# Attention and two MLP layers in one kernel: the first batch's values summed on TensorE, and a new order of work at the start

**Profiler page.** The page is one execution under the profiler, slowest core; times in us unless marked ns, Lnnn a source line. Parts: engine busy times, 40 slices in busy tenths (PEclk is TensorE's granted clock), DMA queues, the critical chain, the costliest instruction groups (busy, mean ns, idle before and its releaser), DMA issues.

```text
span 1694.1 us, 17954 instructions
## 1 busy us (share of the span) xinstructions
PE 1677.0 (99%) x7684; PEld 1393.9 (82%) x7684; DVE 733.5 (43%) x1214; ACT 518.0 (31%) x913; POOL 187.3 (11%) x157
## 2 busy tenths in 40 slices
PE   6999999999999999999999999999999999999999
PEld 4888888888888888888888888888888888888887
DVE  6655655565555656455443323232232323232322
ACT  4533333333333333322343222222222222222222
POOL 5721102020111103001043000000000000000000
PEclk9999999999999999999999999999999999999999
DMA  9103020110302011010223010101010101010000
GB/s 341 66 1 115 0 88 28 50 66 1 115 0 88 29 50 38 0 50 1 75 100 124 1 50 0 50 0 50 0 50 0 50 1 50 0 50 1 25 1 25
DMA packets 28879, 77.69 MB, mean 46 GB/s; under 512 B 1408, under 2 KB 1408, under 8 KB 26752
## 3 DMA queue, kind: packets, MB, share of 16 engines
q1 hardware_dynamic: 28800, 76.55, 12.8%
HBM read 57.67 MB, written 18.87 MB: 45 GB/s over the span
## 4 chain that ended last, share of the span: by engine, by line
PE 98%; DMA 1%; POOL 0%; DVE 0%; ACT 0%; SPq 0%; issue 0%; POOLq 0%
PE acc_ps L466 46%; PE h_ps L458 33%; PE att_ps L458 7%; PE score_ps L458 6%; PE score_ps L509 1%; PE att_ps L488 1%; PE score_ps L488 1%; PE att_ps L500 1%; DMA v_raw<-v 1%; PE att_ps L509 0%; PE acc_ps L585 0%; PE score_ps L510 0%; POOL v_raw L402 0%; PE score_ps L500 0%; PE att_ps L510 0%; DVE probT_lo L854 0%
## 5 line engine op out<-in xcount | busy, mean ns | idle before, releaser
L466 PE MATMUL acc_ps<-g_hi,wout_hi 128*128 128x512 f32 x1152 | 449.7, 390 | 0.0
L466 PE MATMUL acc_ps<-g_hi,wout_lo 128*128 128x512 f32 x1152 | 448.8, 390 | 0.0
L466 PE MATMUL acc_ps<-g_lo,wout_hi 128*128 128x512 f32 x1152 | 448.7, 390 | 0.0
L458 PE MATMUL h_ps<-x_hi,win_hi 128*128 128x512 f32 x828 | 328.9, 397 | 0.0
L458 PE MATMUL h_ps<-x_hi,win_lo 128*128 128x512 f32 x828 | 323.2, 390 | 0.0
L458 PE MATMUL h_ps<-x_lo,win_hi 128*128 128x512 f32 x828 | 322.8, 390 | 0.0
L779 DVE TENSOR_TENSOR h_ps<-h_ps,bent 128x512 f32<-128x512 f32 x207 | 144.9, 700 | 295.6 <-ACT bent L627 208.7
L466 PEld LDWEIGHTS acc_ps<-g_hi,wout_lo 128*128 128x128 f32 x1152 | 216.4, 188 | 44.9
L466 PEld LDWEIGHTS acc_ps<-g_lo,wout_hi 128*128 128x128 f32 x1152 | 216.4, 188 | 44.4
L466 PEld LDWEIGHTS acc_ps<-g_hi,wout_hi 128*128 128x128 f32 x1152 | 216.4, 188 | 44.3
L768 DVE TENSOR_TENSOR g_lo<-h_ps,g_hi 128x512 fp32r<-128x512 f32 x207 | 142.9, 690 | 124.5 <-ACT g_hi L631 124.5
(11 more groups left out here) (127 smaller groups left out, 1478.5 us busy)
## 6 DMA issues: line engine op xcount, KB each, us to landing
stage<-kT SPq DMA_DIRECT2D x16, 576.0 KB, 4.7
x2T_scratch<-out_sb SPq DMA_DIRECT2D x9, 1024.0 KB, 4.2
x_lo<-x2T_scratch SPq DMA_DIRECT2D x9, 1024.0 KB, 7.3
win_raw<-w_in SPq DMA_DIRECT2D x8, 1024.0 KB, 8.8
wout_raw<-w_out SPq DMA_DIRECT2D x8, 1024.0 KB, 10.3
q_sb<-qT SPq DMA_DIRECT2D x8, 1024.0 KB, 4.9
yT<-out_sb SPq DMA_DIRECT2D x8, 1024.0 KB, 5.1
stage<-v SPq DMA_DIRECT2D x7, 1024.0 KB, 5.2
```

The costliest lines, as they stand in the source:

```text
L458: last = nc.tensor.matmul(h_bank(j, layer), w[:, c, j * P:(j + 1) * P], x_[:, c, :], start=(c == 0 and i == 0), stop=(c == KT - 1 and i == 2))
L466: last = nc.tensor.matmul(acc_ps[:, m, :], w[:, j, m * P:(m + 1) * P], g[:, j % GRING, :], start=(j == 0 and i == 0), stop=(j == FT - 1 an ...
```

**Starting point.**

| | us |
|---|---|
| median of 3 runs | 1693.8 (1693.38 to 1695.77) |
| time of the profiled execution | 1695.83 |
| its span | 1694.1 |
| TensorE busy | 1677.0 (99%) |
| VectorE busy | 733.5 (43%) |
| ScalarE busy | 518.0 (31%) |
| GpSimd busy | 187.3 (11%) |

**Task.**

```python
# q, k, v: (8, 8, 576, 64) float32
k_p = k.reshape(B, H, Sp, 8, D).mean(axis=3)
v_p = v.reshape(B, H, Sp, 8, D).mean(axis=3)
scores = scale * q @ k_p.T ; scores -= max(scores) ; attn = exp(scores)
attn = attn / (sum(attn) + 1e-09)
x = (attn @ v_p), as (4608, 512)
h = x @ w_in1                                   # (512, 2048)
g = where(h >= 1, h, where(h <= -1, 0, (h + 1) ** 2 / 4))
x = g @ w_out1                                  # (2048, 512)
h = x @ w_in2 ; g = h - tanh(h) ; y = g @ w_out2
```

**Patch.** For the first batch, GpSimd no longer sums the values. TensorE does it, with eight float32 matmuls against the identity that accumulate in PSUM for the main rows (`FIRST_V`) and eight for the tails (`FIRST_TAILS`), between the scores and the idle products; ScalarE and VectorE round and split them out of PSUM. Six idle products are put ahead of the scores, and those between the tails go from eight to four. VectorE takes the softmax chunk by chunk instead of one unit ahead, and its splits of the tails come after the last reciprocals. q of block 0 comes in three loads ahead of the values instead of two around them. The first two pieces of the weights are rounded and split in two halves each, and the second of them (w_out) is rounded after the last mix instead of after the third turn. Turns 3 and 4 are issued before the first mix. The rest of the diff renumbers the semaphores of the values in the later batches.

```diff
-            half_q = PAIRS * T // 2
-            sp.dma_start(q_flat[:, 0:half_q], qT[0, :, 0:half_q]).then_inc(q_first_loaded, 16)
+            for c in range(2):
+                words = slice(c * PAIRS * P, (c + 1) * PAIRS * P)
+                sp.dma_start(q_flat[:, words], qT[0, :, words]).then_inc(q_part_loaded[c], 16)
+            sp.dma_start(q_flat[:, 2 * PAIRS * P:], qT[0, :, 2 * PAIRS * P:]).then_inc(q_loaded, 16)
             load_v_main(0)
-            sp.dma_start(q_flat[:, half_q:], qT[0, :, half_q:]).then_inc(q_loaded, 16)
             load_v_tails(0)
...
             pool.wait_ge(own_filled, OWN_STEPS)
-            halve_v(0)
+            def split_first_w(i, h):
+                pool.wait_ge([first_w_hi, w_hi_done][h], i + 1)
+                nc.gpsimd.tensor_tensor(w_half(w_lo(i), i, h), w_half(w_raw(i), i, h), w_half(w_hi(i), i, h).bitcast(F32),
+                                        ALU.subtract).then_inc([first_w_split, w_split][h], 1)
+
             for c in range(len(chunks(0))):
                 normalise(0, c)
-            for i in range(6):
+            for i in range(2):
+                for h in range(2):
+                    split_first_w(i, h)
+            for i in range(2, 6):
                 split_w(1, i)
...
+            def idle_products(bank, count):
+
+                for _ in range(count):
+                    nc.tensor.matmul(bank, ident[:], k_diag[:, 1].rearrange("p a k -> p (a k)")[:, 0:T], start=True, stop=True)
+
+            def sum_values(tiles, bank):
+                raw = v_raw(0).rearrange("p (i o d) -> p i o d", i=VTILES, o=POOL)
+                for o in range(POOL):
+                    last = nc.tensor.matmul(bank, ident[:], raw[:, tiles, o, :], start=(o == 0), stop=(o == POOL - 1))
+                return last
+
+            pe.wait_ge(ident_done, 1)
+            pe.wait_ge(zeroed, 1)
+            idle_products(att_ps, 6)
             for k in range(GROUPS * len(chunks(0))):
                 scores(0, k)
...
-            pe.wait_ge(ident_done, 1)
-            pe.wait_ge(shift_done, 4)
-            for c in range(len(chunks(0)) - 1):
+            pe.wait_ge(v_loaded, 16)
+
+            pe.wait_ge(shift_done, 1)
+            sum_values(slice(0, PAIRS), FIRST_V).then_inc(first_v_summed, 1)
+            pe.wait_ge(v_tail_loaded, 16)
+
+            pe.wait_ge(shift_done, 6)
+            sum_values(slice(PAIRS, VTILES), FIRST_TAILS).then_inc(first_tails_summed, 1)
+            for c in range(1, len(chunks(0)) - 1):
                 pe.wait_ge(tail_done, c + 1)
-                idle_products()
+                idle_products(sums[0], 2)
+
+            pe.wait_ge(shift_done, GROUPS * before(1))
             pe.wait_ge(tail_done, before(1))
             turn(0, TAIL_TURN, att_ps)
             pe.wait_ge(norm_done, before(1))
             turn(0, 1, sums[3])
             turn(0, 2, h0)
-            idle_products()
-            pe.wait_ge(v_split, 2)
+            turn(0, 3, h1)
+            turn(0, 4, sums[0])
+
+            pe.wait_ge(first_v_split, 1)
             mix(0, 0, score_ps)
-            turn(0, 3, h1)
             mix(0, 1, sums[1])
-            turn(0, 4, sums[0])
+            pe.wait_ge(v_split, 1)
             mix(0, 2, sums[2])
             mix(0, 3, att_ps)
-            pe.wait_ge(w_split, 1)
+            pe.wait_ge(first_w_split, 1)
             for j in range(LAG):
+                if j == WCH // 2:
+                    pe.wait_ge(w_split, 1)
                 first_product(j, 1, first=(j == 0))
...
+            def round_first_v():
+                act.wait_ge(first_v_summed, 1)
+                act.wait_ge(own_filled, OWN_STEPS)
+                for e in range(2):
+                    last = nc.scalar.mul(v_hi[:, 0, :, e * DH:(e + 1) * DH], FIRST_V, own[:, e:e + 1])
+                last.then_inc(first_v_hi, 1)
...
             place_k(0, 0)
             place_k(0, 1)
-            for c in range(len(chunks(0))):
+            for c in range(3):
                 for g in range(GROUPS):
                     exponent(0, c, g)
-                if c == 2:
-                    act.wait_ge(v_summed, 1)
-
-                    act.wait_ge(shift_done, 1)
-                    nc.scalar.copy(v_sums(0), v_sum[:])
-                    act.wait_ge(own_filled, OWN_STEPS)
-                    round_v(0, [0])
-            round_v(0, [1])
-            round_w(1, 0)
+            round_first_v()
+            exponent(0, 3, 0)
+            round_first_tails([0])
+            exponent(0, 3, 1)
+            round_first_tails([1, 2, 3])
             for i, bank in enumerate([att_ps, acc_ps[:, 3], h_ps[:, 0]]):
                 round_turn(0, i, bank)
-            round_w(1, 1)
+            round_first_w(0, 0)
+            round_first_w(0, 1)
+
+            act.wait_ge(mixed, 1)
             round_turn(0, 3, h_ps[:, 1])
             round_x1(0, 0, score_ps)
+            act.wait_ge(mixed, 2)
             round_turn(0, 4, acc_ps[:, 0])
             round_x1(0, 1, acc_ps[:, 1])
             round_x1(0, 2, acc_ps[:, 2])
             round_x1(0, 3, att_ps)
+            round_first_w(1, 0)
+            round_first_w(1, 1)
             bend(0, 0, 1)
...
-            units = [(c, g) for c in range(len(chunks(0))) for g in range(GROUPS)]
-            find_max(0, *units[0])
-            for k in range(1, len(units)):
-                find_max(0, *units[k])
-                shift(0, *units[k - 1])
-                if k >= 4 and k % 2 == 0:
-                    sum_rows(0, k // 2 - 2)
-                if k >= 5 and k % 2 == 1:
-                    add_eps(0, k // 2 - 2)
-                if k >= 6 and k % 2 == 0:
-                    invert(0, k // 2 - 3)
-            shift(0, *units[-1])
+            find_max(0, 0, 0)
+            find_max(0, 0, 1)
+            shift(0, 0, 0)
+            shift(0, 0, 1)
+            find_max(0, 1, 0)
+            shift(0, 1, 0)
+            sum_rows(0, 0)
+            add_eps(0, 0)
+            find_max(0, 1, 1)
+            invert(0, 0)
+            shift(0, 1, 1)
...
             invert(0, 2)
+            shift(0, 3, 1)
             dve.wait_ge(own_filled, OWN_STEPS)
-            split_v(0, 0)
+            split_first_v(0)
             sum_rows(0, 3)
             add_eps(0, 3)
+            split_first_v(1)
             invert(0, 3)
-            split_v(0, 1)
+            split_first_tails([0, 1], first_v_split)
+            split_first_tails([2, 3], v_split)
```

More of the change, by code:

```diff
@@ L161, in build @@
         q_loaded = sem("q_loaded")
-        q_first_loaded = sem("q_first_loaded")
+        q_part_loaded = [sem("q_part_loaded_0"), sem("q_part_loaded_1")]
         w_loaded = [sem(f"w_loaded_{i}") for i in range(NW)]
@@ L168, in build @@
         w_split = sem("w_split")
+        first_w_hi = sem("first_w_hi")
+        first_w_split = sem("first_w_split")
         zeroed = sem("zeroed")
@@ L177, in build @@
         v_summed = sem("v_summed")
+        first_v_summed = sem("first_v_summed")
+        first_tails_summed = sem("first_tails_summed")
+        first_v_hi = sem("first_v_hi")
+        first_v_split = sem("first_v_split")
         v_hi_done = sem("v_hi_done")
@@ L221, in pair_of @@
             return i - 1
-        def v_sums(b):
-            return score_ps[:, 0:VTILES * DH].rearrange("p (i d) -> p i d", i=VTILES) if b == 0 else v_sum
+        FIRST_V = score_ps[:, 0:PAIRS * DH].rearrange("p (i d) -> p i d", i=PAIRS)
+        FIRST_TAILS = acc_ps[:, 2, 0:2 * DH].rearrange("p (i d) -> p i d", i=2)
         def w_dram(layer, i):
@@ L247, in w_lo, with w_half @@
             return w_piece(i, win_lo, wout_lo)
+        def w_half(piece, i, h):
+            if i % 2 == 0:
+                return piece[:, :, h * WCOLS // 2:(h + 1) * WCOLS // 2]
+            return piece[:, h * WCH // 2:(h + 1) * WCH // 2, :]
         OWN_STEPS = 7 + 2 * (P // GROUP)
@@ L334, in _ @@
                 if n + 1 < BATCH:
-                    sp.wait_ge(v_summed, n + 1)
+                    sp.wait_ge(v_summed, n)
                     load_k(n + 1)
@@ L392, in halve_v @@
             def halve_v(b):
-                if b > 0:
-                    pool.wait_ge(v_split, 2 * b)
+                if b > 1:
+                    pool.wait_ge(v_split, b)
                 raw = v_raw(b).rearrange("p (i e) -> p i e", i=VTILES)
@@ L400, in halve_v @@
                         if level > 0:
-                            pool.wait_ge(v_halved, 4 * b + 2 * part + 1)
+                            pool.wait_ge(v_halved, 4 * (b - 1) + 2 * part + 1)
                         nc.gpsimd.tensor_tensor(raw[:, tiles, 0:w], raw[:, tiles, 0:w], raw[:, tiles, w:2 * w],
                                                 ALU.add).then_inc(v_halved, 1)
-                    pool.wait_ge(v_halved, 4 * b + 2 * part + 2)
+                    pool.wait_ge(v_halved, 4 * (b - 1) + 2 * part + 2)
                     last = nc.gpsimd.tensor_tensor(v_sum[:, tiles], raw[:, tiles, 0:DH], raw[:, tiles, DH:2 * DH], ALU.add)
@@ L472, in scores @@
```

(120 more changed lines are left out.)

**Estimate beforehand.** TensorE bounds the kernel (1677.0 of 1694.1 us); 3.0 us at the first turn plus 0.5 behind it make 3.5, some tenths perhaps lost: 3.3 off 1693.8 gives 1690.5 us, range 1688.6 to 1693.2.

**Effect.**

| | before | after |
|---|---|---|
| median of 18 runs, us | 1695.38 (1693.38 to 1697.03) | 1692.06 (1691.18 to 1692.68) |
| profiled execution: time, us | 1695.83 | 1691.3 |
| its span, us | 1694.1 | 1689.6 |

What follows compares the result with a forecast made beforehand.

Steps and rivals of the forecast that it cites:

- the first turn: Start of the kernel, on TensorE: the first turn starts near 23.1 us instead of 26.07, 3.0 us earlier.
- the early idle products: Ahead of the scores: they warm TensorE up, ending near 9.2 us; scores begin then instead of at 8.70, but run faster.
- the order of the weights: Behind the first turn: ScalarE rounds turn 3 before the second weights (1.92 us at 28.40), giving mix 2 another 0.5 us.
- the level it started from: Whole kernel: 3.3 us taken off a time before of 1693.8 us, giving 1690.5 us.
- The rival of the forecast: Scores and sums: TensorE's clock low again, sums 7 us, first turn after 27 us, time about 1697.5; slower 0.08.
- the idle products of before held the first turn past the tails: Start of the kernel before: idle products hold TensorE until 26.07 us, past GpSimd's last tails at 23.70.

**Why the prediction was right in its direction and size, and where its steps missed.**

The forecast was 1690.5 us (1688.6 to 1693.2), 3.3 us off the 1693.8 us of three runs, just inside the 0.2%. Measured were 1692.06 us against 1695.38, 3.3 us less, with an interval whose middle is at 0.2%.

**The main cause.** Moving the sums of the first batch's values from GpSimd to TensorE is what makes the kernel faster. With the sums put back on GpSimd and everything else as after, the kernel takes 1697.8 us: 5.75 us over after, and 2.3 over the kernel before timed beside it (1695.5). Two things make up the 5.75 us. With GpSimd summing but TensorE kept busy by ten more idle products it takes 1695.7 us. So 3.7 us are GpSimd's lateness: its last tails end at 25.68 us in that trace instead of 21.59, since its six additions stand ahead of its normalising. The other 2.1 us are the clock: where TensorE stands without work its granted clock falls to 0.50, and eight idle pieces take 6.22 us instead of 3.44. The forecast had both: GpSimd normalising only after its sums, and idle products that run at a low clock after TensorE has stood idle.

The Trainium skill, page "TensorE: Matmul & The Clock Gate", section "What's actually happening", has the engine's clock at two levels, 1.2 GHz when idle before and 2.4 GHz when busy. The traces agree: a piece of an idle product (one of the two records that each shows) takes 0.85 us at the one and 0.43 at the other, and the 0.56 to 0.59 of a window of the kernel before holds some of both (by single microseconds from 19 to 23 us the granted clock reads 0.68, 0.50, 0.50 and 0.61).

How much of the 3.3 us is clock can be estimated from the executions of before. Four of 31 have a mean granted clock of 1.000, and take 1693.6 us in the median, some 1.5 over after; the other 27 have 0.999 or less. So about half of the gain is clock that the kernel before loses in most executions. That is an estimate, and no run shows it by itself.

**The rest of the change, without the sums, costs 2.3 us.** The forecast said that loading all of q ahead of the values lands these 1.3 us later. GpSimd took them up at 11.41 us before and at 13.03 with its sums put back behind the new loads, and its last tails then end at 25.22 us instead of 23.70. In the kernel after this delay is nearly hidden: TensorE finishes the scores at 13.12 us, when the values have just landed (near 13.0). The load order was not run alone, and neither was the kernel before with nothing but the sums moved, so how the 2.3 us divide is read from the traces and not shown; part of the 3.7 us above is the price of GpSimd's sums under this load order.

**Step that missed: the first turn.** The forecast put it at 23.1 us, 3.0 earlier; it came at 22.16, 3.9 earlier. The forecast's eight units of scores, from 9.2 to 14 us, are 0.6 us each; at full clock one takes 0.49, so they end at 13.12. In the trace TensorE's own queue sets the first turn, so this is the whole miss: the early products (9.2 us), the main sums (3.5, measured 3.60), the tails (2.0) and the idle products (3.4) were right. VectorE's last reciprocal was taken at 22.3 us and ends at 21.10, but nothing on the path waited for it.

**Step that missed: the early idle products are worth nothing.** The forecast let them warm TensorE up and counted the faster scores. Without them the kernel takes 1692.03 us, the same. The scores then run slower, 1.30 us for the first unit instead of 0.49, but start at 8.12 us instead of 9.20, and the clock has risen before the sums in both cases.

**Step that missed in its mechanism: the order of the weights.** The forecast gave 0.5 us to rounding turn 3 ahead of w_out on ScalarE. The stretch from the first turn to the first product did shrink by 0.6 us (9.17 to 8.55), but w_out had not been in the way. In the kernel before its rounding ends at 30.32 us, and ScalarE then stands idle until TensorE has made turn 3:

```profile
31.48 0.59 ACT L662 CAST probT_hi<-h_ps 128x512 fp32r<-128x512 f32 x1 [1.15 <-PE h_ps L500]
```

What let turn 3 come earlier is not shown alone; the change also issues turns 3 and 4 ahead of the first mix and drops the idle products between turn 2 and the mix. The order of the weights matters only in the kernel after, because there w_in's two halves (2.01 us), which before were rounded ahead of the turns, stand in the same stretch. With w_out rounded ahead of turn 3 the kernel takes 1693.3 us, 1.28 more: from the first turn to the rounding of turn 3 it then takes 6.15 us instead of 4.97, and from the first turn to the first product 9.76 us, against 8.55 after and 9.17 before. So moving w_out back keeps the change from losing there.

**Step that missed: the level it started from, and where luck came in.** The forecast took 3.5 us off the path, and 3.3 off the time; in the traces the first product came 4.5 us earlier, in the medians the time fell by 3.3. The execution of before that was profiled took 0.45 us more than the median of 18, the one of after 0.76 us less, and these two make the difference. So a path read 1.0 us too small met medians that lie 1.2 us closer together than the traces, and that the size of the gain came out to a tenth is luck. The median of three from which the forecast took it off, 1693.8 us, lay 1.6 under that of 18. The measured level is 1.6 us over the point forecast, inside its range.

**The rival of the forecast**, a low clock in the scores and sums, did not come. The first unit of scores takes 0.49 us and the main sums 3.60, and all 18 executions of after have a mean granted clock of 1.000.

**That the idle products of before held the first turn past the tails was true and worth nothing by itself.** Without any of them the kernel before starts the first turn 2.8 us earlier and takes 1695.58 us against 1695.46: turns, the first mix and part of the second then run at the low clock.

**What to carry to other kernels.**

When TensorE waits for a slower engine's sums, ask whether it can do them itself: it ends its own wait, empties the other engine's queue, and keeps its clock up, and here a third of the effect of the sums (2.1 of 5.75 us) was the clock. Idle products paid here, 2.1 us, where TensorE would have stood idle for long ahead of work that sets the end. Where they ended 2.4 us past the work they waited for, in the kernel before, they gave back as much as they brought, and ahead of scores that wait for a load they paid nothing and held those scores up. Before an engine's work is moved out of the way, look whether the next step waited for it at all. Where a start varies from one execution to the next, take the level from many executions, and see where the profiled one lies among them before its path is priced.

**What the runs showed of the hardware that was not expected.**

The granted clock of a window reads 1.00 at the start although matmuls run at half pace: the first four pieces of the early idle products (from 2.29 us) are issued 0.85 us apart, the later ones 0.43. In the kernel before the first scores run as slowly at 8.70 us under a granted clock of 1.00. Only after a first fall, in the windows from 17 or 19 us on, does the number follow the pace in these traces.

The length of that slow stretch changes between executions: twelve early pieces took 6.91 us in one trace and 7.69 in another. The Trainium skill, page "TensorE: Matmul & The Clock Gate", section "What's actually happening", says that the transition moves from run to run, since it depends on where the first matmul lands. The traces agree that it moves, here by 0.78 us; why, no run here shows.

A float32 matmul with 512 columns shows as two records of 0.43 us, 0.86 together, against 0.23 us from one to the next of the rounded kind (fp32r). The Trainium skill, page "FP8 and Floating Point Precision", section "TensorE Precision Notes", counts four passes for true float32. The traces are near it: 0.86 / 0.23 = 3.7.

One of twenty executions of the kernel with the sums put back on GpSimd took 9747.65 us. In its timeline TensorE is slow from its first product to the last:

```profile
2.29 32.27 PE L626 MATMUL att_ps<-k_diag,ident 128*128 128x512 f32 x12 [2.29 <-DVE row_sum L1024]
...
34.22 3.31 PE L526 MATMUL score_ps<-k_diag,q_sb 128*128 128x144 f32 x4
```

Twelve pieces took 32.27 us instead of 6.91, while VectorE's busy time, 743 us, was close to the 733 us of after, and the granted clock read 1.00. The nineteen other executions of the same kernel took 1696.85 to 1698.67 us; the cause stays open.
